# Feed-forward steps ahead of the attention within a slot, eight slots behind instead of nine, and later weight splits

### What is the reference?

```
for t in range(S):
    cur = einsum('bhd,bhe->bhde', u * k_t, v_t)
    y[:, :, t] = einsum('bhd,bhde->bhe', r_t, state + cur)
    state = w * state + einsum('bhd,bhe->bhde', k_t, v_t)
x = y as (1536 tokens, 384)
p = domain_probs / (domain_probs.sum(-1) + 1e-9)
for e in range(4):
    out += p[:, e:e+1] * (maximum(x @ w1[e], 0) @ w2[e])
h = out @ w_in
g = where(h > 0, h, exp(minimum(h, 0)) - 1)
return g @ w_out
```

### What does the change do?

The feed-forward runs 8 slots behind the attention instead of 9. Within a slot TensorE now does `second_step`, `first_step`, and then the whole of the attention; before, the update of the states came first, then `first_step`, `second_step`, and the rest of the attention. The high and low parts of the first expert's weights are made at other slots and behind other units. In the first block, units 1 and 2 are evacuated in two halves of rows, as each fourth unit already was, and the moves of that block wait for unit 0 alone. VectorE waits for the gates of the later experts just before it uses them.

```diff
-LAG = 2 * GP + 1
+LAG = 2 * GP
-WHI_SLOT = [3, 4, 6, 7, 9, 10, 11, 12]
-WLO_UNIT = [2, 3, 4, 4, 5, 6, 6, 7]
+WHI_SLOT = [4, 6, 8, 9, 10, 11, 12, 13]
+WLO_UNIT = [3, 4, 5, 5, 6, 6, 7, 7]
...
-        def heads_of(qq):
-            return [slice(0, D), slice(HP, DP)] if qq == GP - 1 else [slice(0, DP)]
+        def heads_of(u):
+            split = 0 < u < GP or u % GP == GP - 1
+            return [slice(0, D), slice(HP, DP)] if split else [slice(0, DP)]
...
             def move_tail(t):
-                sp.wait_ge(xlo_done, GP * t + GP - 1)
+                sp.wait_ge(xlo_done, GP * t + (GP - 1 if t else 1))
...
             dve.sem_inc(w_free, KT)
-            dve.wait_ge(pb_in, 16)
             def relu_tile(G, i, after=None):
...
+                dve.wait_ge(pb_in, 16)
                 for o in range(KT):
...
             for a in range(JS + LAG + 2):
                 j = a - LAG
+                if j >= 2:
+                    second_step(j - 2)
+                if 0 <= j < JS:
+                    first_step(j)
                 if a + 1 < NA:
                     update(a + 1)
...
-                if 0 <= j < JS:
-                    first_step(j)
-                if j >= 2:
-                    second_step(j - 2)
                 if a < NA:
                     local(a)
                     if a + 1 < NA:
                         scores(a + 1)
                     output(a)
```

More of the change, by code:

```diff
@@ L534, in evacuate @@
                 dve.wait_ge(xhi_done, u + 1)
-                for rows in heads_of(u % GP):
+                for rows in heads_of(u):
                     ins = nc.vector.tensor_tensor(x_unit(1, u, rows), y_unit(rows), x_unit(0, u, rows).bitcast(F32),
```

### What does the profiler show before the change?

One profiled execution on the slowest core, in us unless ns is written; L12 is line 12 of the kernel. 1 busy time (PEld: TensorE's weight loads), 2 busy tenths in 40 slices (PEclk: granted clock), 3 DMA queues, 4 the chain that ended last, 5 costly groups with the idle time before them and its releaser, 6 DMA issues.

```text
span 728.4 us, 14701 instructions
## 1 busy us (share of the span) xinstructions
PE 712.7 (98%) x5777; PEld 620.5 (85%) x5777; DVE 340.4 (47%) x801; ACT 173.5 (24%) x303; POOL 199.3 (27%) x252
## 2 busy tenths in 40 slices
PE   7789999999999999999999999999999999999997
PEld 4679999999999888888888888888889999998987
DVE  7866767666522141423314141433464454645444
ACT  1221111111124111231111231203342324422231
POOL 7996555454407000161000440002600003400000
PEclk9999999999999999999999999999999999999999
DMA  8665534334145000031000230000400002001001
GB/s 243 201 190 183 164 114 137 103 115 115 56 142 173 2 0 0 10 111 51 0 0 0 65 108 0 0 0 22 147 6 0 0 0 65 22 0 44 10 33 43
DMA packets 26446, 48.73 MB, mean 67 GB/s; under 512 B 3824, under 2 KB 13856, under 8 KB 26272
## 3 DMA queue, kind: packets, MB, share of 16 engines
q1 hardware_dynamic: 26400, 48.10, 21.8%
HBM read 44.53 MB, written 2.38 MB: 64 GB/s over the span
## 4 chain that ended last, share of the span: by engine, by line
PE 92%; POOL 3%; DVE 2%; issue 2%; DMA 1%; SPq 0%; ACT 0%; POOLq 0%; DVEq 0%
PE psW L782 9%; PE psW L784 9%; PE psW L783 9%; PE psH L782 8%; PE psH L783 8%; PE psH L784 8%; PE psA L783 6%; PE psA L784 6%; PE psA L782 6%; PE psA L808 4%; PE psY L833 3%; PE psY L784 3%; PE psY L782 3%; PE psY L783 3%; PE psA L793 1%
## 5 line engine op out<-in xcount | busy, mean ns | idle before, releaser
L394 POOL TENSOR_TENSOR w_lo<-raw,w_hi 128x768 fp32r<-128x768 f32 x48 | 90.0, 1888 | 360.0 <-ACT w_hi L683 360.0
L782 PE MATMUL psH<-x,w_hi 128*128 (+1 forms) x324 | 114.1, 352 | 0.0
L784 PE MATMUL psH<-x,w_lo 128*128 (+1 forms) x324 | 111.1, 343 | 0.0
L783 PE MATMUL psH<-x,w_hi 128*128 (+1 forms) x324 | 111.0, 342 | 0.0
L782 PE MATMUL psW<-h_hi,w_hi 128*128 128x256 f32 (+1 forms) x288 | 97.0, 337 | 0.0
L784 PE MATMUL psW<-h_hi,w_lo 128*128 128x256 f32 (+1 forms) x288 | 96.8, 336 | 0.0
L783 PE MATMUL psW<-h_lo,w_hi 128*128 128x256 f32 (+1 forms) x288 | 96.8, 336 | 0.0
L613 DVE SCALAR_TENSOR_TENSOR h_lo<-psA,h_hi 128x512 fp32r<-128x512 f32 x36 | 24.9, 692 | 102.1 <-ACT h_hi L705 102.1
L784 PE MATMUL psA<-x,w_lo 128*128 x180 | 70.4, 391 | 0.0
L783 PE MATMUL psA<-x,w_hi 128*128 x180 | 70.3, 391 | 0.0
L782 PE MATMUL psA<-x,w_hi 128*128 x180 | 70.0, 389 | 0.0
(11 more groups left out here) (117 smaller groups left out, 1269.3 us busy)
## 6 DMA issues: line engine op xcount, KB each, us to landing
raw<-in_w_units SPq DMA_DIRECT2D x48, 384.0 KB, 3.1
arena<-in_rows SPq DMA_DIRECT2D x20, 288.0 KB, 3.1
arena<-in_v_l SPq DMA_DIRECT2D x20, 288.0 KB, 2.8
arena<-p_scratch SPq DMA_DIRECT2D x1, 2304.0 KB, 10.3
out<-acc SPq DMA_DIRECT2D x12, 192.0 KB, 1.9
arena<-in_k_t SPq DMA_DIRECT2D x20, 112.0 KB, 2.2
arena<-in_r_t SPq DMA_DIRECT2D x20, 112.0 KB, 2.3
arena<-in_rows SPq DMA_DIRECT2D x20, 96.0 KB, 3.2
```

Of the source, the lines that this page charges most:

```text
L394: nc.gpsimd.tensor_tensor(w_lo[:, f, :], raw[:, f % RAW, :], w_hi[:, f, :].bitcast(F32), ALU.subtract).then_inc(w_done, 1)
L782: pe.matmul(o, a_hi, b_hi, start=start, stop=False, skip_group_check=True)
L783: pe.matmul(o, a_hi, b_lo, start=False, stop=False, skip_group_check=True)
L784: return pe.matmul(o, a_lo, b_hi, start=False, stop=stop, skip_group_check=True)
```

### How fast was the old version?

| | |
|---|---|
| measured time, median of 3 | 730.86 us (730.13 to 731.22) |
| the profiled execution's own time | 730.5 us |
| its span | 728.4 us |
| TensorE busy | 712.7 us (98%) |
| VectorE busy | 340.4 us (47%) |
| GpSimd busy | 199.3 us (27%) |
| ScalarE busy | 173.5 us (24%) |
| chain that ended last: TensorE's share | 92% |

### What was expected?

TensorE was taken to set the time, its work unchanged. From 730.9 us, less 1.2 for the lead, plus 3.5 for block boundaries and 1.0 for sums, came 734.2 us, range 731.0 to 737.0; slower had chance 0.73.

### What happened to the run time?

New time over old: 1.0124, so slower.

The changed kernel took 741.1 us (median of 4; 737.1 to 742.7), the kernel before 731.04 us beside it: a ratio of 1.0124 on record, 95% interval 1.009 to 1.0159. That is slower, as forecast, but by 10.1 us and not by 3.3, and outside the range. Of the runs of the kernel before that are reported further down, one of 1425.85 us was disturbed and is left out; all others are fast runs.

The account below looks back on a forecast made before the run.

Parts of the forecast that it names:

- The change can only remove idle time of the lead or add waits: TensorE shows no idle time from 60 to 80 us and keeps the same work, so only waits can change.
- The lead gains 1.2 us: At the kernel's start, the wait removed less the cost of split evacuations: about 2.0 - 0.8 = 1.2 us net gain.
- 2.0 for GpSimd's keys: In the lead, TensorE's 1.98 us wait for unit 5's keys, late behind weight splits on GpSimd, was taken as gone.
- 0.8 for two units evacuated in halves: In the lead, evacuating units 1 and 2 in halves costs 0.8 us for each unit, perhaps half hidden by earlier keys.
- TensorE stands 0.7 us at each of five block boundaries: A later block's first step waits for the last unit's low part, 1.68 us, behind one 1.08 us second step: 3.5 us.
- The sums hold up the next second step by 0.2 us: A finished block's sums follow a later low part and may delay the next second step five times: 1.0 us.

### Why was the prediction wrong about the size?

**The main cause: TensorE's clock.** The forecast was 734.2 us; the kernel took 741.1 us, and 740.9 us when it was run again. Most of the 6.9 us that were missed is a term that the sum did not have: about 4.6 us in the lead and 1.5 us behind the last block. In the lead, the part up to about 46 us in which TensorE often waits, its granted clock fell from 1.00 to 0.50, from 2.4 to 1.2 GHz, behind waits of 1.46 to 1.79 us, so that the same 24 matmuls took 1.55 us instead of 0.92 us. With matmuls that compute nothing of use put into four waits of the lead, and everything else left in place, the lead kept clock 1.00 and the kernel took 736.22 us, 4.6 us less. Work was added, no dependence was taken away, and the time fell, so these microseconds are not the waits'. By the span, in which instructions run, the idle work is worth 3.8 us (738.2 to 734.4 us at the median); the other 0.8 us lie outside it, and no run says what they are.

The Trainium skill, page "TensorE: Matmul & The Clock Gate", section "What's actually happening", says that the clock is throttled by default and that activity releases the throttle. The idle work agrees with that: with it, and with VectorE's sums put ahead of the low part, the mean clock was 0.999 to 1.000 in all ten runs.

**The steps of the sum, one by one.**

- *The change can only remove idle time of the lead or add waits, TensorE's work staying the same.* This is the step that failed. The amount of work stays, its speed does not. The profile before had clock 1.00 in every window of the part that changes, but it was one execution: in other runs the same kernel had a mean clock down to 0.992, so it stood close to the edge already. Idle work brought its span from 729.2 to 728.4 us.
- *The lead gains 1.2 us: 2.0 for GpSimd's keys, less 0.8 for two units evacuated in halves, half of their price being hidden.* In the waits of the lead the gain was about 0.5 us: those for keys fell from 3.3 to 0.8 us, those for evacuations grew from 4.0 to 6.0 us. The price of 0.8 us for each of the two units was right, but none of it was hidden (0.66 to 1.46 us and 0.65 to 1.47 us), and the wait for the block's last unit grew from 1.46 to 1.79 us. The slow clock then cost far more than the 0.5 us.
- *TensorE stands 0.7 us at each of five block boundaries, 3.5 us.* This was right. A unit's low part is made 1.7 us after its output, and one second step covers only part of that. The next step started 0.68 us late, five times, 3.4 us. The idle time that the profile shows, 0.52 to 0.53 us each, is less, because a matmul recorded with 0.28 us is otherwise followed after 0.12 us.
- *The sums hold up the next second step by 0.2 us, five times, 1.0 us.* That VectorE's sums of a finished block come late was right, the place and the size were not. Where attention follows the steps in a slot, nothing was held up that the profile shows. Behind the last block there is no attention left to cover it, and TensorE waited 1.95 us at once, which made its next matmul 2.1 us late. The clock then fell: 16 matmul starts took 3.44 us (222.97 to 226.41) instead of 16 x 0.12 = 1.92 us, 1.5 us more. With VectorE's sums put ahead of the low part of the same slot, the wait and the slow stretch were gone; beside the kernel that had only the idle work, that order is worth 736.22 - 732.65 = 3.57 us.

**The account.** The kernel before with idle work took 730.19 us. The changed kernel with idle work and with the sums put first took 2.46 us more: 3.4 us for the boundaries, less about 1 us, of which the waits of the lead show 0.5 us. Without the turned sums it took another 3.57 us, and without the idle work another 4.64 us, which makes 740.86 us. These are differences of runs in a row, so that they add up is no proof by itself; the traces bear out the first in the main and the second, and the clock of the lead the third. (The runs are of two chips, on which the kernel before took 731.84 and 731.85 us.) The waits alone would have come out near the forecast: of the seven runs with idle work in the lead alone, the three with a mean clock of 0.999 or more took 734.3 to 735.0 us. That is in part luck: the term for the sums was 1.1 us too small and the lead's gain 0.7 us too large, while the forecast started from 730.9 us, 0.7 us above the kernel before with idle work.

**What stays open.** The account depends on the order in which the repairs are made. With the sums turned alone the kernel took 734.83 us, so the idle work was worth 2.2 us there and not 4.6; its lead had a clock of 0.91 where the changed kernel's had 0.83, with the same program on TensorE. Which of the waits brings the clock down is not settled either: the split evacuation alone, put into the kernel before, cost 0.26% (0.05 to 0.48) with a lead clock of 0.87 in its profile, but its two longer waits account for that much time, and the changed kernel has other waits in the lead as well. The weights' new places and VectorE's later wait for the gates were not tried by themselves; TensorE shows no new wait for them.

### What carries over to other kernels?

Where TensorE is the limit, an added or moved wait of one or two microseconds has two prices, the wait and the half clock that may follow it: 2.1 us and 1.5 us behind the last block. In the lead the waits hardly changed in sum, and the slow clock cost some 4 us. A clock of 1.00 in one profile does not mean that a lead with many waits is safe; look at the clocks of several runs, and put idle matmuls into the waits to see what the clock costs. Price a wait by the start of the work behind it and not by the idle time alone, where instructions overlap: 0.68 us against 0.53 us here. When a dependence is put one step closer, look at the last trip too, where the work that covered it has run out.

### What did the hardware show?

The clock fell in some runs and not in others. The mean clock of the kernel before was 0.992 to 1.000, and its lead holds waits of 1.46 and 1.98 us that in the profiled execution brought no fall at all. The wait of 1.95 us behind the changed kernel's last block was followed by half clock (matmuls of 0.41 to 0.44 us); the same wait of 1.95 us in the profile with idle work in the lead was not (clock 1.00). The Trainium skill, in the same section of the same page, says that the watch on activity runs free of the kernel's start, and that the moment at which the clock changes varies for that reason; whether this is what made the falls here come and go, no run shows.
